# 48 TensorE transposes of the identity ahead of the first tile of an attention and mixture-of-experts kernel

### What is the reference?

```python
def _attn_ref(q, k, v, n_sink, window):
    scores = scale * np.matmul(q, k.transpose(0, 1, 3, 2))
    keep = is_sink | in_window
    scores = np.where(keep, scores, -1000000000.0)
    a = np.exp(scores - np.max(scores, axis=-1, keepdims=True))
    a = a / (np.sum(a, axis=-1, keepdims=True) + 1e-09)
    return np.matmul(a, v)
...
def reference(**kwargs):
    attn_out = _attn_ref(**attn_kwargs)
    x = attn_out.transpose(0, 2, 1, 3).reshape(B * S, H * D)
    x = _moe_ref(x=x, **moe_kwargs)      # (1536, 512), 8 experts, hidden 1024
    return _moe2_ref(x=x, **moe2_kwargs) # all tokens through all 8 experts
```

### What was edited?

After the definitions of the attention's functions and before the first `transpose_qk`, TensorE transposes the identity 48 times into bank 0, which nothing reads before the first scores overwrite it. It stands behind the wait for the identity, and no new wait or semaphore comes with it.

```diff
@@ -1456,6 +1456,9 @@
                                          skip_group_check=True)
                 last.then_inc(pv_done, 1)
 
+            for _ in range(48):
+                pe.transpose(ps[:, 0, 0:PART], ident[:, :], ident[:, :])
+
             transpose_qk(0, 0)
             transpose_qk(0, 1)
             pe.wait_ge(sinks_loaded, 16 * B * 2)
```

### Where does the old version spend its time?

How to read it: one execution, slowest core, us unless ns; L and a number is a source line. 1 busy time by engine, 2 the same in 40 slices (tenths; PEclk the granted TensorE clock), 3 DMA queues, 4 the chain that set the end, 5 groups by cost and what they waited for, 6 DMA issues and landing times.

```text
span 1487.7 us, 18347 instructions
## 1 busy us (share of the span) xinstructions
PE 1403.9 (94%) x6807; PEld 1165.0 (78%) x6808; DVE 512.7 (34%) x923; ACT 355.9 (24%) x627; POOL 248.7 (17%) x270
## 2 busy tenths in 40 slices
PE   5999629999688999999999999999999999999999
PEld 4899318888567888888888888888888888888887
DVE  7887434242255222222222222222222222222222
ACT  4787224242221121111112111111211111121110
POOL 2121341222411120211112021111202111120200
PEclk9999959999889999999999999999999999999999
DMA  5351455121220010100001010000001010000001
GB/s 104 79 113 50 66 137 210 42 99 42 87 90 29 29 31 26 57 29 29 28 28 29 27 56 25 32 28 28 28 28 56 16 40 28 28 28 28 1 15 71
DMA packets 71031, 74.37 MB, mean 50 GB/s; under 512 B 43026, under 2 KB 43220, under 8 KB 70996
## 3 DMA queue, kind: packets, MB, share of 16 engines
q1 hardware_dynamic: 64996, 65.45, 15.2%
q0 software_dynamic: 2960, 8.40, 1.7%
q10 hardware_dynamic: 3040, 0.06, 0.1%
HBM read 63.35 MB, written 10.54 MB: 50 GB/s over the span
## 4 chain that ended last, share of the span: by engine, by line
PE 90%; DVE 3%; issue 3%; DMA 2%; POOL 1%; ACT 0%; POOLq 0%; SPq 0%; DVEq 0%
PE ps L1751 35%; PE ps L1721 34%; PE ps L1618 6%; PE ps L1640 5%; PE ps L1453 2%; PE ps L1412 1%; PE ps L1382 1%; DMA token_list<-token_iota,dest 1%; PE ps L1627 1%; PE ps L1447 1%; PE ps L1367 1%; PE ps L1557 1%; PE ps L1395 1%; POOL wsplit L684 1%; DMA v_all<-in_v_dram 1%
## 5 line engine op out<-in xcount | busy, mean ns | idle before, releaser
L1721 PE MATMUL ps<-x_hi,wsplit 128*128 128x512 f32 x1536 | 485.0, 391 | 1.4 <-DVE x_lo L1273 1.4
L1751 PE MATMUL ps<-wsplit,h_hi 128*128 128x512 f32 x1536 | 474.2, 390 | 0.0
L1721 PEld LDWEIGHTS ps<-x_hi,wsplit 128*128 128x128 f32 x1536 | 289.5, 188 | 61.8 <-DVE x_lo L1273 1.8
L1751 PEld LDWEIGHTS ps<-wsplit,h_hi 128*128 128x128 f32 x1536 | 288.8, 188 | 59.9
L861 ACT ACTIVATE h_hi<-ps 128x512 fp32r<-128x512 f32 x192 | 114.8, 598 | 867.0 <-PE ps L1721 867.0
L1721 PE MATMUL ps<-x_lo,wsplit 128*128 128x512 f32 x768 | 299.9, 391 | 0.0
L1751 PE MATMUL ps<-wsplit,h_lo 128*128 128x512 f32 x768 | 299.3, 390 | 0.0
L684 POOL TENSOR_TENSOR wsplit<-stage,wsplit 128x2048 fp32r<-128x2048 f32 x32 | 147.1, 4597 | 819.8 <-ACT wsplit L857 819.8
L1296 DVE SCALAR_TENSOR_TENSOR h_lo<-ps,h_hi 128x512 fp32r<-128x512 f32 x192 | 132.7, 691 | 406.1 <-ACT h_hi L861 405.9
L1338 DVE SCALAR_TENSOR_TENSOR acc<-ps,mix,acc 128x512 f32<-128x512 f32 x192 | 143.9, 751 | 347.9 <-PE ps L1751 347.9
L1721 PEld LDWEIGHTS ps<-x_lo,wsplit 128*128 128x128 f32 x768 | 144.8, 189 | 29.8
(11 more groups left out here) (236 smaller groups left out, 957.4 us busy)
## 6 DMA issues: line engine op xcount, KB each, us to landing
stage<-in_moe_w_dram SPq DMA_DIRECT2D x40, 1024.0 KB, 5.2
first_raw<-in_moe_w_dram SPq DMA_DIRECT2D x4, 1024.0 KB, 26.8
q_raw<-in_q_dram SPq DMA_DIRECT2D x12, 256.0 KB, 3.2
k_raw<-in_k_dram SPq DMA_DIRECT2D x12, 256.0 KB, 4.0
v_all<-in_v_dram SPq DMA_DIRECT2D x12, 256.0 KB, 4.3
x_rows_dram<-x_rows SPq DMA_DIRECT2D x12, 256.0 KB
y_rows<-y_rows_dram SPq DMA_DIRECT2D x12, 256.0 KB, 5.3
out_dram<-acc SPq DMA_DIRECT2D x12, 256.0 KB, 2.0
```

The costliest lines, as they stand in the source:

```text
L1721: last = pe.matmul(ps[:, f, :], w_part[:, ws], x_part[:, kc, toks], start=(kc == 0 and n == 0), stop=(kc == KD - 1 and n == 2))
L1751: last = pe.matmul(ps[:, 4 + t, :], h_part[:, s % 2, kc, ts], w_part[:, ks], start=(kc == 0 and n == 0), stop=(kc == 3 and n == 2))
```

### How long did it take before?

| | before |
|---|---|
| time, median of 3 | 1487.86 us (1487.76 to 1490.2) |
| profiled execution, span | 1487.7 us |
| TensorE matmul busy | 1403.9 us, 94% |
| VectorE busy | 512.7 us, 34% |
| share of TensorE in the chain that ended last | 90% |
| share of VectorE in that chain | 3% |

### What did the forecast say?

VectorE was taken to set the pace from 12 to 30 us, TensorE to be on the chain from 30 to 38 us. Gains of 0.5 + 2.3 us with the clock kept, 0.5 if lost, weighed about 2 us: 1485.8 us, range 1482.6 to 1489.6.

### Did it help?

Run time stayed within half a per cent, down by 0.2%.

| | before | after |
|---|---|---|
| time, median of 20 runs each | 1488.62 us (1484.74 to 1490.38) | 1484.95 us (1481.0 to 1489.41) |
| profiled execution, span | 1487.7 us | 1483.4 us |
| ratio after to before | | 0.998, 95% interval 0.9972 to 0.9987 |

The change makes the kernel about 3 us faster (the ratio; the medians differ by 3.7 us), with the runs of either kernel spread over 6 to 8 us.

The account below looks back on a forecast made before the run.

Parts of the forecast that it names:

- The gap is long enough and the clock rises within it: TensorE's gap from 1.50 to 9.57 us: clock rises half way, 48 transposes need about 7.7 us, end near 9.3 us.
- the loss of 2.3 us: Clock does not rise during the 48 transposes, first tile starts 2.3 us late: 1491.0 us; chance of slower 0.13.
- The first four transposes of the first tile save 0.5 us: Start of the attention: the first four transposes, 1.10 us, become about 0.55 us, a gain of 0.5 us.
- 2.3 us more from 30 to 38 us, if the clock survives until then: Attention, TensorE on the chain: scores, transposes and smaller pieces halve, about 2.3 us, only if VectorE-bound idle time keeps the clock.
- The slow stretch near 57 us: Clock dip at 57 us costs 0.8 us in one group, perhaps 1.6 in all; it may go, stay or move.
- Behind 60 us nothing changes but the start: The kernel after 60 us: no change expected except that it starts at a different time.

### Why the prediction came out right, for a reason that it did not have

The main cause of the gain is not the faster clock but a pause that the longer code happened to remove. At the end of the attention TensorE jumps over a branch that this input never takes, and in the kernel before it then sits idle for 1.25 us (1.36 us in a second trace), on the path that sets the end. With 96 more instructions ahead of the jump the pause is gone. 6, 24 or 48 transposes of one element, which leave the array as idle as before, remove it too and make the kernel 1.8 us faster in the mean of 30 runs (1.2 us in the 24 of them with 24 or 48). The full transposes, with the code lengthened to 256 instructions, have the pause again and gain nothing (ratio 1.0005, 0.9997 to 1.0014).

- **The gap is long enough and the clock rises within it: right.** The prediction gave the 48 transposes 7.7 us and an end near 9.3 us. They took 7.42 us and ended at 8.98 us, ahead of the load that releases the first tile at 9.49 us. So the loss of 2.3 us that it named as the strongest other side did not come.
- **The first four transposes of the first tile save 0.5 us: right.** They took 0.65 us in the traces with the full transposes and 1.10 to 1.13 us in those without, and the chain behind them starts 0.5 us earlier. Little more was to be had there: VectorE's idle time ahead of its first operation on q was 0.50 us in the kernel before (0.39 us in its second trace) and nothing after the change.
- **2.3 us more from 30 to 38 us, if the clock survives until then: this is the step that failed.** The prediction weighed it so that the whole came to about 2 us. In the three traces with full transposes at the start the granted clock was down at 0.50 by 13 us, in the stretch in which TensorE waits for VectorE, and from 29.2 or 29.3 us on the scores took 1.66 us and the eight transposes behind them 1.71 us, as before the change. That term is nothing.
- **The slow stretch near 57 us, where eight transposes take 1.71 us instead of 0.87 us, may go, stay or move: it is a difference of executions.** One trace of the kernel before has it and another has not. Of the other traces with an idle start, those with 6 and 128 small transposes have it and those with 24, with 48 and with the transposes in the branch have not. Of the three with full transposes one has it, the one with 256 instructions. No trace ties it to the change.
- **"Behind 60 us nothing changes but the start": wrong, and this is the missing term.** The pause was in the trace of the kernel before, at 155.78 to 157.03 us, charged to a VectorE operation that the waiting transposes did not need. From the last matmul of the attention to the first matmul of the gate (the routing's logits) the five traces with the pause took 2.43, 2.69, 2.75, 3.20 and 4.01 us, the last with the clock falling right behind the pause; all five without it took 1.32 us. That is 1.7 us in the mean, close to the measured 1.8 us. The rest of the kernel doesn't part the two groups: from the first matmul of the gate to the end the traces with the pause took 1328.3 to 1329.2 us and those without 1327.6 to 1329.9 us.

The predicted 1485.8 us lies 0.85 us from the measured 1484.95 us by luck: the missing term is about as large as the one that came to nothing. The gain itself was put at 2 us, from a median of 1487.86 us in three runs; in 20 runs the kernel before has 1488.62 us and the gain is 3 us.

Open is how much the fast start adds on top. With the pause gone the kernels with full transposes are 1.0 us faster than those with small ones (2.8 against 1.8 us, standard error 0.6; 1.6 us without the kernel with six), with the pause there 0.55 us slower (standard error 0.7). The traces suggest that the 0.5 us of the start lasts. Where the slow stretch near 57 us is absent and the clock rose late, the attention ends at 154.44 and 154.21 us with full transposes and at 154.89, 155.09 and 155.16 us without. In the pair of traces of the two kernels, though, the lead was gone at 37.8 us. So 0.5 us is called shown up to 29.3 us, and no more.

Open too is the cause of the pause in the sequencer itself. It comes and goes with where the code lies (there at 0 and 256 instructions more, gone at 12, 48 and 96), and it doesn't hang on the jump's target alone, since 96 instructions put inside the skipped branch left it there (1.7 us, ratio 1.0002). In none of the five pauses does the profile have a DMA packet, of instructions or of data, so a fetch of instructions by DMA is not shown as what TensorE waits for.

### What carries over to other kernels?

An edit that adds or removes instructions moves all code behind it, and a pause behind a jump can come or go with that; before a gain of a microsecond or two is put down to what the instructions do, run the same number of instructions that do nothing. A fast clock bought ahead of a stretch in which another engine sets the pace can be lost again in that stretch: here it was back at 0.50 by 13 us and paid for the matmuls of the first tile alone. And an idle TensorE whose named releaser wrote nothing that the next instruction reads is to be looked at as a pause of the sequencer, and counted by what it ends on the path, the fall of the clock included.

### What did the runs show of the hardware?

- The granted clock column read 1.00 up to the first change that it recorded, also where matmuls ran at half rate: eight transposes of 128x128 took 1.71 us at 26 us and 0.87 us at 64 us. In the traces with a rise at 5 us the fall at 12 to 13 us is recorded, and the same slow matmuls stand beside 0.50. The mean clocks of two kernels (0.967 to 0.973 after, 0.975 to 0.979 in the runs with an idle start) must not be compared for that reason.
- The time at which the clock first rose in a kernel with an idle start differed between executions. In one, scores at 29.7 us were already fast (0.98 us for 12 instead of 1.66 us), and its attention ended at 151.5 us, 3.4 to 4.3 us before those of the two traces of the kernel before. The Trainium skill, TensorE: Matmul & The Clock Gate, section What's actually happening, says that one kernel shows a different number of slow matmuls from run to run; the traces agree. How much of the spread of 6 us comes from this is not shown.
- 48 transposes of one element took 1.33 us and 128 took 3.33 us, 26 to 28 ns each, and neither raised the clock: the first four full transposes behind them took 1.13 us in both traces.
